# Where the high pieces of the normed input are made: spread over the last attention pair and its tail

## The edit

Five of the eight high pieces of token groups 0 and 1 stay in the last pair, one behind each of the steps 1, 3, 5, 7 and 10. The other three go to the tail: one at its step 0, ahead of the square root (`root`), two at its step 1. On VectorE, at each tail step, the low pieces are issued ahead of `rows_of_factors` instead of behind it; the two meet only at step 1.

```diff
+        HIGHS_BESIDE_EXPS = {1: 0, 3: 1, 5: 2, 7: 3, 10: 4}
+        HIGHS_IN_TAIL = {0: (5,), 1: (6, 7)}
...
-                    if s and not ahead and j % 3:
+                    if s and not ahead and j in HIGHS_BESIDE_EXPS:
                         if j == 1:
                             act.wait_ge(gates_in, 48)
                             act.wait_ge(scores_ready, PAIR_STEPS * LAST_PAIR)
-                        tg, c = divmod(2 * (j // 3) + j % 3 - 1, C)
+                        tg, c = divmod(HIGHS_BESIDE_EXPS[j], C)
                         high_xn(0, c, cols_of(tg))
+                    if not s and j in HIGHS_IN_TAIL:
+                        for n in HIGHS_IN_TAIL[j]:
+                            tg, c = divmod(n, C)
+                            high_xn(0, c, cols_of(tg))
                     if not s and j in (1, 2, 3):
                         high_xn(1, j - 1)
...
+                    if not s and j in LATE_LOWS:
+                        lows_xn(DVE_LOWS[LATE_LOWS[j]])
                     if not s and j == 1:
                         rows_of_factors(0)
-                    if not s and j in LATE_LOWS:
-                        lows_xn(DVE_LOWS[LATE_LOWS[j]])
```

## The program it belongs to

```python
attn_out = _attn_ref(**attn_kwargs)              # 16 heads, 768 positions, 64 wide
x = np.ascontiguousarray(attn_out.transpose(0, 2, 1, 3)).reshape(B * S, H * D)   # 1536 x 512

def _moe_ref(x, w_gate, w_val, w_out, rms_g):
    rms = np.sqrt(np.mean(x * x, axis=-1, keepdims=True) + 1e-06)
    xn = x / rms * rms_g
    g = xn @ w_gate
    silu = g * (1.0 / (1.0 + np.exp(-g)))
    val = xn @ w_val
    return (silu * val @ w_out).astype(np.float32)
```

## The kernel as it stood

| what | us |
|---|---|
| median of 3 runs | 762.32 |
| the profiled execution's own time | 762.22 |
| its span in the profile | 760.5 |
| TensorE (PE) busy | 744.0 (98%) |
| VectorE (DVE) / ScalarE (ACT) / GpSimd (POOL) busy | 475.6 / 377.0 / 300.9 |
| one `maxes` L1577 (DVE), one of a step | 0.946 |
| one `lows` L1597 (DVE), two of a step | 0.548 |
| one `exps` L1294 (ACT), one of a step, and its accumulator read | 0.907, 0.205 |
| one `highs` L1304 (ACT), two of a step | 0.491 |
| one `high_xn` L1331 of 128x384 (ACT) | 0.612 |
| one matmul of a gate unit, L991 (PE) | 0.334 |
| granted clock of TensorE, mean of the execution | 0.995 |

### Its profile

How to read it: one execution, slowest core, us unless ns; L and a number is a source line. 1 busy time by engine, 2 the same in 40 slices (tenths; PEclk the granted TensorE clock), 3 DMA queues, 4 the chain that set the end, 5 groups by cost and what they waited for, 6 DMA issues and landing times.

```text
span 760.5 us, 13422 instructions
## 1 busy us (share of the span) xinstructions
PE 744.0 (98%) x4556; PEld 678.6 (89%) x4556; DVE 475.6 (63%) x930; ACT 377.0 (50%) x675; POOL 300.9 (40%) x346
## 2 busy tenths in 40 slices
PE   6999999999999999999999999999999999999996
PEld 5899899989888999999999998888899988889985
DVE  8899999999987764344434453336366654665430
ACT  5988898888898411111111123443435454455531
POOL 7778777778888654433333200111110111010111
PEclk9999999999999999999999999999999999999998
DMA  7797788688410131121111022003046767776400
GB/s 216 208 277 210 212 238 211 191 196 223 118 34 29 35 118 42 56 66 45 41 41 41 0 97 83 29 28 139 33 160 207 227 199 239 258 219 200 157 25 23
DMA packets 54677, 98.33 MB, mean 129 GB/s; under 512 B 7042, under 2 KB 21390, under 8 KB 54625
## 3 DMA queue, kind: packets, MB, share of 16 engines
q1 hardware_dynamic: 50390, 87.69, 39.1%
q0 software_dynamic: 2240, 6.31, 2.4%
q10 hardware_dynamic: 1995, 3.65, 2.1%
HBM read 57.99 MB, written 22.89 MB: 106 GB/s over the span
## 4 chain that ended last, share of the span: by engine, by line
PE 85%; DVE 10%; issue 2%; ACT 2%; POOL 0%; POOLq 0%; DVEq 0%; ACTq 0%
PE ps_s L991 13%; PE ps_t L1149 13%; PE ps_s L1229 8%; PE ps_t L991 7%; PE ps_t L944 6%; PE ps_p L1244 6%; PE ps_t L1244 6%; PE ps_s L1234 4%; DVE pT_l L1597 4%; PE ps_o L991 3%; PE ps_p L991 3%; PE ps_s L929 3%; PE ps_s L930 3%; DVE negmax L1577 3%; PE ps_o L959 1%
## 5 line engine op out<-in xcount | busy, mean ns | idle before, releaser
L741 POOL TENSOR_SCALAR probs<-probs,rden,alone 128x768 f32<-128x768 f32 x95 | 92.8, 991 | 33.5 <-DVE rden L1591 33.5
L1597 DVE TENSOR_TENSOR pT_l<-ps_t,pT_h 128x384 fp32r<-128x384 f32 x192 | 97.5, 548 | 5.2 <-ACT pT_h L1304 4.1
L991 PE MATMUL ps_s<-xn,w_h 128*128 128x384 f32 x384 | 97.4, 334 | 0.0
L1294 ACT ACTIVATE probs<-ps_s,negmax 128x768 f32<-128x768 f32 x96 | 87.1, 907 | 16.9 <-DVE negmax L1577 15.9
L1577 DVE TENSOR_REDUCE negmax<-ps_s 128x1 f32<-128x770 f32 x96 | 90.8, 946 | 4.4 <-PE ps_s L930 3.6
L1304 ACT ACTIVATE pT_h<-ps_t 128x384 fp32r<-128x384 f32 x192 | 85.2, 491 | 15.6 <-PE ps_t L944 14.2
L944 PE MATMUL ps_t<-ident,probs 128*128 128x128 f32 x576 | 87.2, 282 | 3.2 <-DVE pT_l L1597 2.6
L944 PEld LDWEIGHTS ps_t<-ident,probs 128*128 128x128 f32 x576 | 63.2, 141 | 22.6 <-DVE pT_l L1597 10.4
L1772 DVE TENSOR_TENSOR expert_w<-piece,expert_w 128x2048 fp32r<-128x2048 f32 x32 | 72.5, 2288 | 17.3 <-ACT expert_w L1459 17.2
L870 POOL DMA_INDIRECT out_dram<-rows_out,rows_in x16 | 16.0, 1001 | 168.1 <-ACT rows_out L1489 168.1
L991 PEld LDWEIGHTS ps_s<-xn,w_h 128*128 128x128 f32 x384 | 69.3, 188 | 0.0
(11 more groups left out here) (286 smaller groups left out, 1684.8 us busy)
## 6 DMA issues: line engine op xcount, KB each, us to landing
piece<-in_moe_w_dram SPq DMA_DIRECT2D x32, 1024.0 KB, 5.6
routed<-filler SPq DMA_DIRECT2D x60, 257.0 KB, 4.7
k_a<-qk_h SPq DMA_DIRECT2D x28, 192.0 KB
rows_in<-routed ACTq DMA_DIRECT2D x7, 481.9 KB, 4.6
rawv<-in_v_dram SPq DMA_DIRECT2D x8, 384.0 KB, 6.0
w_raw<-in_moe_w_gate_dram SPq DMA_DIRECT2D x12, 256.0 KB, 3.1
w_raw<-in_moe_w_val_dram SPq DMA_DIRECT2D x12, 256.0 KB, 3.4
wo_raw<-in_moe_w_out_dram SPq DMA_DIRECT2D x12, 256.0 KB, 2.6
```

The lines of the kernel that those rows point to most:

```text
L741: nc.gpsimd.tensor_scalar(pr, pr, rden[:, j:j + 1], alone[:, j:j + 1], ALU.mult, ALU.add).then_inc(norm_done, 4 - own if j % 3 == 1 else 1)
L991: mm = nc.tensor.matmul(unit_banks[tg][w][:, 0:G], a_[par][:, w, c, :], xn_at(tg, part, c), start=(n == 0), stop=(n == 3 * C - 1))
L1294: nc.scalar.activation(probs[:, j].rearrange("p (a n) -> p a n", a=2), third(ps_s[j % 2]), ACT.Exp, bias=negmax[:, j:j + 1], accum_out=psu ...
L1597: nc.vector.tensor_tensor(pT_l[u % 4][:], ps_t[kt % 2][:, 0:G], pT_h[u % 4][:].bitcast(F32), ALU.subtract).then_inc(low_ready, 1)
```

## Timing with the edit

The kernel needs nearly the same time, 0.37% less.

With the change the kernel takes 759.14 us, the median of 6 runs (758.94 to 760.22); the kernel before took 762.30 us in 6 runs (761.50 to 762.75). The ratio is 0.9963 with a 95% interval of 0.9953 to 0.9972, which on 762.3 us is 2.8 us less. In a second measurement, on the chip of later experiments, it was 759.05 against 761.85 us, ratio 0.9964 (0.9950 to 0.9977). So the kernel is 0.37% faster. The forecast was 1.9 us.

What follows compares the result with a forecast made beforehand. TensorE was taken to bound the stretch, though not fully. Terms 1.35 - 0.4 + 0.7 gave about 1.65 us, with a few tenths more 1.9 us, so 760.4 us, range 759.4 to 761.9.

Steps and rivals of the forecast that it cites:

- What bounds the stretch: Last attention pair: TensorE bounds it, but not fully, busy 26.18 of 28 us, with ScalarE and VectorE close behind.
- This ceiling: Last pair: it can give back at most TensorE's idle 1.8 us plus about 0.17 us a stall hidden by modelled matmul ends.
- The three stalls behind half copies: TensorE's waits at 218.67, 234.33 and 242.52, 0.53, 0.49 and 0.33 us with hidden parts, would go: 1.35 us.
- The stall of the tail behind the low pieces: Tail, TensorE at 250.39: its 0.53 us stall goes with low pieces in VectorE's wait, 0.7 us with the hidden part.
- A few tenths more from stalls that also shorten: Stalls of TensorE released by VectorE also shorten, a few tenths of a us, taking about 1.65 us to 1.9.
- The 0.4 us taken back because VectorE would set the pace: Last pair: VectorE comes next with about 7.0 us of work per three steps, so 0.4 us of the gain is lost.
- The pieces at steps 3, 7 and 10: Last pair: high pieces now at these steps should sit in ScalarE's own waits.
- The three pieces put off to the tail: Tail: these high pieces, 1.85 us of ScalarE, fall where it otherwise waits for turns.
- The other side, stalls that only move: Step 3's piece delays the `highs` 0.6 us, tail pieces delay square root and turned factors, stalls only move: 762.6 us.

## Afterwards

### Why the direction was right and the gain larger than forecast

The kernel got 2.6 us shorter by its trace (2.8 by the ratio of the runs, 759.14 for 762.30 us), and all of it is time that TensorE had stood still in the last attention pair and the tail behind it. The main cause is the place of ScalarE's high pieces. Before the change, 0.62 us of them stood between a half copy of the values and the `highs` at steps 2, 5, 8 and 11, and TensorE's next turn waited for what hangs on the `highs`. With the new places alone, and VectorE's order as it was, pair and tail together were already 2.1 us shorter. The change clears three of those four places (step 5 keeps its piece): the pair from the exponentials of step 1 to those of step 11 went from 25.99 to 24.67 us, and the tail from 16.99 to 15.69 with the help of the new order on VectorE.

- What bounds the stretch: right. TensorE was busy for 26.18 of 28 us in the pair and is busy for 26.94 now; in the 20 us behind it for 20.00 instead of 19.32. The 504.3 us behind the tail did not change, so the gain went to the end whole.
- The stretch could give back at most TensorE's booked idle time in the pair, 1.8 us, and 0.17 us a stall, said the prediction. This ceiling left out the waits inside the turns (below); it did no harm, as the pair gave back 1.32 us.
- The three stalls behind half copies, forecast at 0.53 + 0.49 + 0.33 = 1.35 us: measured 0.50 + 0.48 + 0.31 = 1.29. Adding 0.17 us to each idle time that the profile books was nearly right; it was 0.14 to 0.16. Matmuls start 0.17 us apart in full flow but are booked with 0.33, so a wait that follows one looks shorter by the difference. The Trainium skill says on its page Perfetto Trace Analysis, section Per-engine timelines, that a matmul's end in a profile is computed and not observed; this case's rows agree, with a booked idle time of 0.36 us that was worth 0.50.
- The stall of the tail behind the low pieces, forecast at 0.7 us: measured 0.69 between the turns of tail steps 2 and 3.
- "A few tenths more from stalls that also shorten", 0.25 us in the sum: measured 0.64. This term was undersized. A turn has two halves, each waiting for its own low part (`lows`), and the second wait is inside the booked length of the group: turns of 1.01 and 0.92 us became 0.88 or 0.82, worth 0.14, 0.13, 0.20 and 0.08 us. The durations 1.01 and 0.92 stood in the rows that were read for their idle times alone, and turns without a wait, of 0.82 us, in the same trace (231.78). The stall ahead of the turn of step 7, 0.34 us before and 0.25 after, gave the other 0.09.
- The 0.4 us taken back because VectorE would set the pace: wrong, nothing was taken back. Its work for three steps was put at 7.0 us by adding mean durations. But with the change the three steps from step 2 to step 5 took 6.77 us (215.96 to 222.73), less than that floor, since the booked times overlap: two low parts with a mean of 0.548 us take 1.02 together. From the maximum at 216.92 to the one at 223.74, three steps of its own, VectorE took 6.82 us and had nothing to do for 0.24 of them. And the wait that TensorE has among these steps, 0.30 us at 221.38, is for GpSimd's rows. With the piece of step 5 moved to step 6 the pair fell by a further 0.53 us, to 24.13, so VectorE was not the next limit. This term and the one above, +0.25 and -0.4 in the forecast and +0.64 in the trace, are the difference between the forecast and the 2.6 us.
- The pieces at steps 3, 7 and 10 fall into ScalarE's own waits: right. With seven pieces at steps 1, 3, 4, 6, 7, 9 and 10 the pair took 24.16 us, the same as with five of them (24.13).
- The three pieces put off to the tail fall where ScalarE waits for turns and cost nothing there: right. Its wait for the turn of tail step 2 fell from 2.38 to 1.00 us. But their being put off is not what brings the gain. With all eight in the pair, only the one at step 5 beside a half copy, pair and tail took 40.46 us for 40.36. With five in the pair, four of them beside half copies, the pair took 26.35 us, more than before the change; 0.4 us of it is a wait for GpSimd, to which the fourth piece came late, and even without that it would be 25.9. It is the place and not the amount of work that counts.
- The two parts overlap a little. With the spread alone the tail was 16.17 us, with the order alone 16.20, with both 15.69, from 16.99: 0.82 and 0.79 us singly, 1.30 together. The shared 0.3 us is in the stall that the low pieces cause in the old order: with the new places alone they took 1.77 us instead of 2.07, beside other operations of GpSimd, and the stall was 0.23 us instead of 0.53.
- The range began at 759.4 us, and the median of the six runs lies just below it, at 759.14; by the ratio it is 759.5. The forecast fell short by 0.7 us by the trace. The two terms that were off, the one too small and the one that should not have been, both made it too small, so nothing cancelled by luck. The other side, stalls that only move, did not happen.

The kernel with the lowest median goes on in the same direction: seven high pieces in the pair with none beside a half copy, one in the tail, 758.53 us against 759.05 for the change on that chip, and a pair shorter by 0.50 us. Moving the one piece of step 5 to step 6 is as good by its pair, 0.53 us shorter.

### What to carry to other kernels

Where several engines pass a pipeline on with nearly no slack, ask where a piece of side work stands in an engine's queue before asking how long it is: put it behind the operation after which that engine waits anyway, not ahead of one that another engine waits for. Nor may it come so late that a third engine waits for its result, as GpSimd did for 0.4 us here. When stalls are priced from a profile of TensorE, compare the booked length of the stalled group with that of an unstalled one as well, since waits hide inside it and behind the modelled matmul ends; here four waits inside turns were 0.55 us together, and the modelled ends hid about 0.15 us of each stall. A floor made by adding mean durations of an engine is too high when consecutive operations overlap in the books.

### What the runs showed of the hardware

A VectorE operation with two inputs in SBUF (a low piece of 128x384, 0.61 us alone) waits for GpSimd operations that read SBUF: it took 1.17 us when it began 0.07 us behind a square, and two took 2.43 us beside a row of squares and sums. Where a piece was held it ended 0.40 to 0.42 us behind the booked end of the GpSimd operation (243.98 behind 243.58, 251.75 behind 251.34, 255.30 behind 254.88). The wait goes the other way too: a square that begins beside a low piece took 1.12 us instead of 0.83. With GpSimd only writing in their place, two pieces that ran beside it took 1.13 us, as two do alone. One input of GpSimd's is enough to hold a piece: in a kernel where its squares and sums were replaced by one-input operations, one piece beside such an operation took 0.75 us and two together 1.39, though the others beside one kept their 0.6. How the time that VectorE is held follows from the form of GpSimd's operation is not settled. The low parts of the attention, which read one input from PSUM, kept their 0.55 us in all of these kernels.

The Trainium skill has on its page SBUF — State Buffer, section Who interferes with whom, that VectorE and GpSimd share one pair of ports, that this pair is an exclusive lock, and that VectorE with two SBUF inputs meets GpSimd only where that reads. The runs agree: the held pieces follow the end of GpSimd's operation, and the two beside writes were not held. For the time it did not matter with the new order on VectorE: with 0.668 us for the average low piece instead of 0.927 the tail took 15.70 us for 15.69. With the old order it did, as the pair of low pieces then stood between the turned factors and what TensorE waited for: 2.07 us for it went with a stall of 0.53 us, 1.77 with one of 0.23.
